# Second expert layer: the last block behind the loop, the gates' table behind the last gather, the first loads in another order

### What is the reference?

```python
# retention attention: q, k, v of shape (4, 8, 576, 64)
ret = (q @ k.T / 8) * Dmat                   # Dmat = gamma_h ** (i - j), zero above the diagonal
x = (ret @ v) as 2304 tokens x 512
# first layer, dense, width 1536
xn = x / sqrt(mean(x * x) + 1e-6) * rms_g
x = (silu(xn @ w_gate) * (xn @ w_val)) @ w_out
# second layer: 8 experts of width 1024, one of them for each token
e = argmax(x @ moe2_w_gate);  gate_w = softmax(x @ moe2_w_gate)[e]
eom = sigmoid(x @ moe2_w_output_gate)[e]
out = gate_w * eom * (relu(x @ w1[e]) @ w2[e])
```

### What was edited?

The loops on PE, ACT, DVE and POOL run over all blocks but the last, and the last block stands behind them as code of its own: it transposes no next tokens, splits no next weights, and makes its last down products in the order 0, 1 of step 6, then 0, 1 of step 7, then both of slot 2. The gates' one-hot columns are made after the last of the first gathers instead of in down step 7, and summed by 18 matmuls of their own (`match_gates`) after the first tokens are picked; `match_rest` then sums token numbers of the last six tiles only. In the first layer's second and third block m5 goes ahead of m1. For the first unit `qt` is loaded ahead of `kr` and `kt` ahead of `kdec`, and the first `decay_k` waits for `kr` alone. The block's gates are copied straight from the table rather than through `rec_next`.

```diff
@@ -417,8 +420,8 @@
             def load_mask(hp):
                 sp.dma_start(mask[:, hp, :], c_mask[:, hp, :]).then_inc(s_mask[hp], 16)
 
-            sp.dma_start(kr[:, 0].rearrange("p c d -> p (c d)"), plane(k_rows, 0)).then_inc(s_inkv[0], 16)
             sp.dma_start(qt[:, 0, :], plane(q_t, 0)).then_inc(s_inqk[0], 16)
+            sp.dma_start(kr[:, 0].rearrange("p c d -> p (c d)"), plane(k_rows, 0)).then_inc(s_kr0, 16)
             load_mask(0)
             sp.dma_start(decay[:, 0, :], c_decay[:, 0, :]).then_inc(s_decay[0], 16)
             for u in range(1, UNITS):
...
@@ -714,22 +717,21 @@
                     if last and f == 5:
                         gates()
                         pool.wait_ge(s_pad, 16 * FRESH)
-                    if last and f == 7:
-                        gate_columns()
                     if last and f == F1 - 4:
                         gather_first((0, 1))
                     if last and f == F1 - 3:
                         gather_first((2,))
 
 
+            gate_columns()
+
             def next_record(j):
                 columns = bass.ds(j * GROUPS + GROUPS, GROUPS)
-                nc.gpsimd.tensor_copy(rec_next[:, :, 0], tab_id[:, columns]).then_inc(s_rec, 1)
-                nc.gpsimd.tensor_copy(rec_next[:, :, 1].bitcast(F32), tab_gate[:, columns]).then_inc(s_rec, 1)
...
@@ -750,16 +752,18 @@
                         bounds_check=TOK - 1, oob_is_err=False).then_inc(s_out, 16)
 
             pool.wait_ge(s_plan, 1)
-            nb = pool.value_load(nblocks[0:1, 0:1], min_val=1, max_val=MAXB)
-            pool.wait_ge(s_tab, 4)
+            nb = pool.value_load(nblocks[0:1, 0:1], min_val=MINB, max_val=MAXB)
+            final = pool.value_load(nblocks[0:1, 1:2], min_val=MINB - 1, max_val=MAXB - 1)
+            pool.wait_ge(s_tab, 3)
             next_record(0)
             pool.wait_ge(s_ylate, 16 * FRESH)
             gather(0)
-            with pool.Fori(1, nb) as j:
+            with pool.Fori(1, final) as j:
                 scatter(j)
                 hold(pool, s_cur, j + 1)
                 next_record(j)
                 gather(j)
+            scatter(final)
             scatter(nb)
 
 
...
@@ -1091,8 +1095,12 @@
                 link(V.tensor_copy(id_low[:], ids[:, NCOL:2 * NCOL]))
                 V.scalar_tensor_tensor(out=tab_id[:, 0:NCOL], in0=ids[:, 0:NCOL], scalar=float(P),
                                        in1=id_low[:], op0=ALU.mult, op1=ALU.add).then_inc(s_tab, 1)
-                V.tensor_reduce(tab_gate[:, 0:NCOL], ids[:, PARTS_ID * NCOL:].rearrange("p (i c) -> p c i", i=PARTS_GATE),
-                                AX.X, ALU.add).then_inc(s_tab, 1)
+
+            def take_gates():
+
+                dve.wait_ge(s_gsum, 1)
+                parts = banks[0:GROUP, GATES, 0:PARTS_GATE * NCOL].rearrange("p (i c) -> p c i", i=PARTS_GATE)
+                V.tensor_reduce(tab_gate[:, 0:NCOL], parts, AX.X, ALU.add).then_inc(s_tab, 1)
 
             def pick_slots(g):
 
...
@@ -1212,25 +1221,30 @@
                                            in1=h2H[:, p, :].bitcast(F32), op0=ALU.max,
                                            op1=ALU.subtract).then_inc(s_h2L, 1)
                     gates = rec_cur[:, :, 1].bitcast(F32)
+                    if isinstance(j, int) and f == 1:
+                        take_gates()
                     if isinstance(j, int) and f == F2 - 1:
                         dve.wait_ge(s_tab, 4)
                         V.tensor_copy(rec_cur[:, :, 0], tab_id[:, 0:GROUPS])
                         V.tensor_copy(gates, tab_gate[:, 0:GROUPS]).then_inc(s_cur, 1)
                         tails_x(j, 1)
-                    elif f == F2 - 1:
+                    elif f == F2 - 1 and not last:
                         tails_x(j, 1)
                     elif f == 3 and not isinstance(j, int):
 
                         dve.wait_ge(s_out, j * (16 * GROUPS))
-                        dve.wait_ge(s_rec, j * 2)
-                        V.tensor_copy(rec_cur[:, :, 0], rec_next[:, :, 0])
-                        V.tensor_copy(gates, rec_next[:, :, 1].bitcast(F32)).then_inc(s_cur, 1)
-                    split_up(j, f + 2)
-                    split_down(j, f + 1)
+                        dve.wait_ge(s_rec, j)
+                        V.tensor_copy(rec_cur[:, :, 0], rec_next[:])
+                        V.tensor_copy(gates, tab_gate[:, bass.ds(j * GROUPS, GROUPS)]).then_inc(s_cur, 1)
+                    if not last or f + 2 < F2:
+                        split_up(j, f + 2)
+                    if not last or f + 1 < F2:
+                        split_down(j, f + 1)
 
             routed(0)
-            with dve.Fori(1, nb) as j:
+            with dve.Fori(1, final) as j:
                 routed(j)
+            routed(final, last=True)
 
 
         @block.scalar
...
@@ -1258,7 +1272,10 @@
             def decay_k(u):
 
                 p, hp = u % 2, u % PAIRS
-                act.wait_ge(s_inkv[p], (u // 2 + 1) * N_KV)
+                if u == 0:
+                    act.wait_ge(s_kr0, 16)
+                else:
+                    act.wait_ge(s_inkv[p], (u // 2 + p) * N_KV)
                 wait(act, s_upd, u - 1)
                 for e in range(2):
                     c = slice(e * HD, (e + 1) * HD)
...
@@ -1456,9 +1473,9 @@
             def plane0(x):
                 return x[0:1].rearrange("o p m -> (o p) m")
 
+            act.dma_start(kt[:, 0, :], plane0(k_t)).then_inc(s_inqk[0], 16)
             act.dma_start(kdec[:], c_kdec).then_inc(s_kdec, 16)
-            act.dma_start(kt[:, 0, :], plane0(k_t)).then_inc(s_inqk[0], 16)
-            act.dma_start(vr[:, 0].rearrange("p c d -> p (c d)"), plane0(v_rows)).then_inc(s_inkv[0], 16)
+            act.dma_start(vr[:, 0].rearrange("p c d -> p (c d)"), plane0(v_rows)).then_inc(s_vr0, 16)
             act.wait_ge(s_zero, 2)
             S.activation(one_sig[:], eps[:, 0:1], ACT.Abs_reciprocal_sqrt)
             act.wait_ge(s_kdec, 16)
...
@@ -1554,9 +1571,11 @@
 
             LAST_DOWN = {0: 3, 1: 5, 2: 6}
 
-            def scaled(j, g):
-
-                wait(act, s_down2, j * (F2 * GROUPS) + (F2 - 2) * GROUPS + LAST_DOWN[g])
+            FINAL_DOWN = {0: 3, 1: 4, 2: 6}
+
+            def scaled(j, g, last=False):
+
+                wait(act, s_down2, j * (F2 * GROUPS) + (F2 - 2) * GROUPS + (FINAL_DOWN if last else LAST_DOWN)[g])
                 S.activation(yo[:, g, :], banks[0:GROUP, g, :], ACT.Copy,
                              scale=rec_cur[:, g, 1:2].bitcast(F32)).then_inc(s_yo, 1)
 
@@ -1567,12 +1586,15 @@
                 high_y(i)
             heads_x(0, 0, FIRST_X)
             act.wait_ge(s_plan, 1)
-            nb = act.value_load(nblocks[0:1, 0:1], min_val=1, max_val=MAXB)
-            with act.Fori(0, nb) as j:
+            final = act.value_load(nblocks[0:1, 1:2], min_val=MINB - 1, max_val=MAXB - 1)
+            def hidden2(j, f):
+
+                wait(act, s_up, j * F2 + (f + 1))
+                S.activation(h2H[:, f % 2, :], banks[:, 3 + f % 2, 0:SLOTS], ACT.Relu).then_inc(s_h2H, 1)
+
+            with act.Fori(0, final) as j:
                 for f in range(F2):
-                    p = f % 2
-                    wait(act, s_up, j * F2 + (f + 1))
-                    S.activation(h2H[:, p, :], banks[:, 3 + p, 0:SLOTS], ACT.Relu).then_inc(s_h2H, 1)
+                    hidden2(j, f)
                     if f < F2 - 1:
                         heads_up(j, f + 2)
                         heads_down(j, f + 1)
@@ -1585,6 +1607,16 @@
                 scaled(j, 2)
                 heads_down(j, F2)
 
+            for f in range(F2):
+                hidden2(final, f)
+                if f + 2 < F2:
+                    heads_up(final, f + 2)
+                if f + 1 < F2:
+                    heads_down(final, f + 1)
+            hold(act, s_cur, final + 1)
+            for g in range(GROUPS):
+                scaled(final, g, last=True)
+
 
         @block.tensor
         def _(pe):
...
@@ -1841,20 +1875,30 @@
 
                 ids = banks[0:GROUP, COUNT, IDS]
                 pe.wait_ge(s_ids, 1)
-                pe.wait_ge(s_gcol, 3 * PARTS_GATE - 1)
-                for t in range(TILES):
-                    i0 = PARTS_ID if t < TILES - FRESH else 0
-                    i = mm(ids[:, i0 * NCOL:], in_rowB[:, t, :], id_colB[:, t, i0:].rearrange("p i c -> p (i c)"),
+                for t in range(TILES - FRESH, TILES):
+                    i = mm(ids, in_rowB[:, t, :], id_colB[:, t].rearrange("p i c -> p (i c)"),
                            start=False, stop=t == TILES - 1, skip_group_check=True)
                 i.then_inc(s_idsum, 1)
+
+            def match_gates():
+
+                pe.wait_ge(s_gcol, 3 * PARTS_GATE - 1)
+                pe.wait_ge(s_y, TILES)
+                for t in range(TILES):
+                    i = mm(banks[0:GROUP, GATES, 0:PARTS_GATE * NCOL], in_rowB[:, t, :], gate_colB[:, t].rearrange("p i c -> p (i c)"),
```

(79 more changed lines are left out.)

### Where does the old version spend its time?

How to read it: one execution, slowest core, us unless ns; L and a number is a source line. 1 busy time by engine, 2 the same in 40 slices (tenths; PEclk the granted TensorE clock), 3 DMA queues, 4 the chain that set the end, 5 groups by cost and what they waited for, 6 DMA issues and landing times.

```text
span 810.6 us, 15160 instructions
## 1 busy us (share of the span) xinstructions
PE 788.7 (97%) x5109; PEld 699.8 (86%) x5109; DVE 467.3 (58%) x815; ACT 436.4 (54%) x853; POOL 428.0 (53%) x434
## 2 busy tenths in 40 slices
PE   8998899999999999999999999999999999999996
PEld 7887798997889999688999977798888888888885
DVE  3489675674646767542666636654545545545553
ACT  3566655664665656466655525364554545545443
POOL 3579986796767788665787625820122112211221
PEclk9999999999999999999999999999999999999998
DMA  9984341223311241321124112254456455564553
GB/s 328 325 279 144 132 155 54 77 71 113 117 40 53 78 153 56 95 62 53 53 76 133 53 55 71 71 165 151 148 159 197 142 175 156 165 190 154 163 184 103
DMA packets 48268, 104.33 MB, mean 129 GB/s; under 512 B 6672, under 2 KB 8083, under 8 KB 47734
## 3 DMA queue, kind: packets, MB, share of 16 engines
q1 hardware_dynamic: 43702, 92.09, 35.0%
q0 software_dynamic: 4080, 10.92, 4.6%
q10 hardware_dynamic: 432, 0.63, 0.2%
HBM read 94.18 MB, written 11.80 MB: 131 GB/s over the span
## 4 chain that ended last, share of the span: by engine, by line
PE 85%; POOL 8%; issue 3%; DMA 1%; DVE 1%; ACT 1%; SPq 0%; POOLq 0%; DVEq 0%; ACTq 0%
PE banks L1709 10%; PE banks L1711 9%; PE banks L1710 9%; PE banks L1954 5%; PE banks L1952 5%; PE banks L1953 5%; PE banks L1771 5%; PE banks L1773 5%; PE banks L1772 5%; PE banks L1693 5%; PE banks L1695 5%; PE banks L1694 5%; POOL dL L605 2%; POOL AL L591 2%; PE banks L1808 2%
## 5 line engine op out<-in xcount | busy, mean ns | idle before, releaser
L1709 PE MATMUL banks<-BH,AH 128*128 128x384 f32 x504 | 170.4, 338 | 3.7 <-ACT p_m L1360 2.7
L1711 PE MATMUL banks<-BH,AL 128*128 128x384 f32 x504 | 168.5, 334 | 0.0
L1710 PE MATMUL banks<-BL,AH 128*128 128x384 f32 x504 | 168.5, 334 | 0.0
L1709 PEld LDWEIGHTS banks<-BH,AH 128*128 128x128 f32 x504 | 94.6, 188 | 10.8 <-issue 5.0
L591 POOL TENSOR_TENSOR AL<-s_ab,AH 128x1024 fp32r<-128x1024 f32 x36 | 88.4, 2455 | 25.0 <-ACT AH L1314 25.0
L1710 PEld LDWEIGHTS banks<-BL,AH 128*128 128x128 f32 x504 | 94.6, 188 | 0.1
L1711 PEld LDWEIGHTS banks<-BH,AL 128*128 128x128 f32 x504 | 94.6, 188 | 0.0
L747 POOL DMA_INDIRECT out<-yo,rec_cur x24 | 23.0, 957 | 131.6 <-ACT yo L1560 115.7
L1771 PE MATMUL banks<-dH,hidH 128*128 128x512 f32 x216 | 85.8, 397 | 3.2 <-POOL dL L605 2.3
L605 POOL TENSOR_TENSOR dL<-wraw,dH 128x256 fp32r<-128x256 f32 x72 | 62.3, 886 | 45.4 <-ACT dH L1330 45.2
L1772 PE MATMUL banks<-dL,hidH 128*128 128x512 f32 x216 | 84.4, 391 | 0.0
(11 more groups left out here) (206 smaller groups left out, 1680.6 us busy)
## 6 DMA issues: line engine op xcount, KB each, us to landing
wraw<-w_moe SPq DMA_DIRECT2D x168, 256.0 KB, 2.7
wraw<-w_moe SPq DMA_DIRECT2D x36, 512.0 KB, 3.5
vr<-v_rows SPq DMA_DIRECT2D x15, 320.0 KB, 4.6
qt<-q_t SPq DMA_DIRECT2D x16, 288.0 KB, 5.0
kt<-k_t SPq DMA_DIRECT2D x15, 288.0 KB, 4.4
kr<-k_rows SPq DMA_DIRECT2D x16, 256.0 KB, 3.4
hid<-w_out_t SPq DMA_DIRECT2D x3, 1024.0 KB, 7.6
y_rows<-y_sb SPq DMA_DIRECT2D x4, 768.0 KB, 6.7
```

Source lines behind the costliest of these rows:

```text
L1709: mm(to, wh, bh, start=first and k == 0, stop=False, skip_group_check=True)
L1710: mm(to, wh, bl, start=False, stop=False, skip_group_check=True)
L1711: i = mm(to, wl, bh, start=False, stop=k == 1, skip_group_check=True)
```

### How long did it take before?

| what | before |
|---|---|
| median of 3 runs | 811.57 us |
| profiled execution | 812.42 us, span 810.6 us |
| PE busy | 788.7 us, 97% of the span |
| DVE / ACT / POOL busy | 58% / 54% / 53% |
| chain that ended last | PE 85%, POOL 8%, issue 3%, DMA 1% |

### Did it help?

New time over old: 0.9932, so faster.

The changed kernel takes 807.01 us (median of 4 runs, 806.08 to 807.88) against 812.05 us before (median of 4); the ratio is 0.9932 with a 95% interval of 0.9914 to 0.995, so it is faster by 0.5 to 0.9%. The profiled execution of the changed kernel is the slowest of its four.

| what | before | after |
|---|---|---|
| time of the profiled execution | 812.42 us | 807.88 us |
| its span | 810.6 us | 805.6 us |
| PE busy | 788.7 us (97%) | 786.5 us (98%) |
| POOL busy | 428.0 us | 423.1 us |
| chain: PE / POOL | 85% / 8% | 87% / 6% |

The account below looks back on a forecast made before the run. TensorE, busy 97% of the span, was taken to bound the kernel; gains of 0.9 + 1.6 + 0.4 + 0.9 = 3.8 us led from 811.6 to about 807.8 us. Predicted 807.9 us, range 804.8 to 811.8 us.

Parts of the forecast that it names:

- Gates' table: Near the first layer's end: columns moved behind the gathers gain 1.6 us, shorter table sum 0.4 us or less.
- the two waits for the low weights: Near the first layer's end: TensorE's waits of 0.82 and 0.77 us go when GpSimd's gate columns move; 1.6 us gained.
- TensorE's shorter table sum: Six of 18 table matmuls stay, 18 go behind the picked tokens, partly hidden by waiting; nets 0.4 us or less.
- Product order in the first layer: Second and third block: m1 between m5 and m3 removes the 0.58 us wait in each; 0.9 us for both together.
- m1's consumer, now closer: First layer: m1's own consumer comes closer behind it, so only 0.9 us was taken for both 0.58 us waits.
- The end: Last block: two transpose sets leave TensorE's path; last of three scatters, following the first in its pitch, gains 0.9 us.
- each of the two sets of six transposes: Last block: each set leaves TensorE's path, 0.74 us as recorded but about 0.5 us of advance.
- the third scatter follows the first at GpSimd's pitch: At the end: first scatter starts from slot 0's sum, behind one transpose set; others follow, each about 1.3 us behind.
- The start: First loads: unit 0 may begin earlier, but that only lengthens the second unit's wait for its qt; nothing gained.
- The strongest way to the other side: Last block: leaving the loop stalls TensorE and feeders some microseconds, early m5 only swaps waits; about 814 us.

### Why was the prediction right, and which terms were mis-sized?

The prediction gave 807.9 us with a range of 804.8 to 811.8 us, from a sum of 3.8 us gained: nothing at the start, 0.9 us from the product order in the first layer, 2.0 us from the gates' table and 0.9 us at the end. The time measured is 807.01 us against 812.05 us before, ratio 0.9932 (0.9914 to 0.995). The sum of the terms was too small by a quarter. The waits that it named vanished and the work that it named left TensorE's path, but each of the three gains was larger than its term. The chances leaned the other way: 0.50 for a change within 0.5% against 0.42 for the faster one that came, whose interval ends at 0.5%. Part of the nearness is luck. From the first layer on, the profiled executions differ by 5.9 us (728.1 against 722.2), and not by 3.8; a start of the first layer that came 0.94 us later in this one execution, and 0.5 us more outside the span, took back 1.4 us of that.

**The main cause is that GpSimd no longer makes the gates' columns ahead of the weights that TensorE waits for.** With the gates' table alone as before, the changed kernel took 809.14 us and its second layer started 2.6 us later; of the 5.0 us that the span lost in all, this is the largest part. That it is GpSimd's order and not TensorE's work was shown by moving only GpSimd's columns back, with TensorE's matmuls as in the changed kernel: 811.11 us, ratio to before 0.9984 (0.9968 to 1.0), and 3.5 us lost up to the second layer. In that run TensorE waited 2.17 us for the low part of the weights in place of none in the changed kernel.

Term by term:

- *Gates' table, forecast 2.0 us, measured 2.6 us.* The prediction had the mechanism, but split it wrongly: 1.6 us for the two waits for the low weights (0.82 and 0.77 us), and 0.4 us for TensorE's shorter table sum. The table sum of 1.39 us and the 0.20 us ahead of it lay in the shadow of the same delay: when only the sum was short and GpSimd's columns stayed early, the sum took 0.46 us and the wait behind it 2.17 us instead of 0.82. The release of GpSimd is worth 3.53 us, and the gate matmuls behind the picked tokens, recorded at 1.18 us, cost 0.95 us of it (3.53 less the 2.58 us that the whole part is worth).
- *Product order in the first layer, forecast 0.9 us, measured 1.7 us.* The step that failed is the guess that m1's consumer, now closer, would take back some of the two waits of 0.58 us. It took back nothing: no wait took the old one's place. Each wait cost more than its 0.58 us, since the first matmul behind it was longer too (0.44 us against 0.34). With m1 ahead of m5 again the kernel took 809.70 us, and the products came 0.70 us later behind the first of the two waits, 1.56 us behind the second and 1.67 us in the down products that follow; 0.04 us more counted from the start of the first layer.
- *The end, forecast 0.9 us, measured 1.3 us at the last scatter.* The prediction took each of the two sets of six transposes as about 0.5 us of TensorE's advance, and let the last scatter gain by way of the first slot's sum, behind one set only. When both were put back, with the old order of the down products, they cost TensorE 0.58 and 0.60 us, and the third scatter lost 1.30 us. The forecast that the third scatter follows the first at GpSimd's pitch holds for the changed kernel (797.99, 799.23, 800.48). It does not hold before the change: the reading that each starts about 1.3 us behind the one before is wrong for the second, which starts 1.64 us behind the first (802.27, 803.91, 805.18) because it waits 0.67 us for ScalarE's second slot. So both sets of transposes stood ahead of the last scatter, and not one only.
- *The start, forecast nothing, not resolved.* The reasoning that an earlier first unit only lengthens the wait for the second unit's `qt` holds: the wait went from 1.13 to 2.00 us. But the load did not keep its time: the scores started at 10.00 to 10.37 us in six traces with the new order and at 9.85 and 9.98 us in two with the old, and the profiled execution of the changed kernel began its first layer 0.94 us later than the one before. Whether that is the order's doing is not shown: with the old order in the changed kernel the time was 807.58 us, not to be told from 807.01 us, and its four spans (804.4 to 806.5 us) lie no lower than the changed kernel's (803.9 to 805.6 us). Issuing the third unit's loads 1.7 us later didn't bring the `qt` forward (10.37 us), so why it came later in these traces is open.
- *The strongest way to the other side, a stall on leaving the loop, about 814 us:* it did not come. From the first product of the second layer to the first of the last three up matmuls it is 255.85 us before (541.16 to 797.01, all in the loop) and 255.86 us after (537.79 to 793.65, with the exit in between). The Trainium skill, in "Runtime: NRT & Kernel Launch", section "Instruction fetch mechanics", says that a taken branch to a target outside the pages at hand stalls for their fetch. No such stall is seen on TensorE on this way out of the loop into some new code.

In the span the ledger closes: +0.94 at the start, -1.75 in the first layer (1.7 of it the product order), -2.56 at the table, -1.16 in the last block, -0.17 to the last scatter and -0.3 behind it make the 5.0 us. The profiled time fell by 4.5 us only (812.42 to 807.88): outside the span there were 1.8 us before and 2.3 us after. That is no chance of one execution: it was 1.8 to 1.9 us in all timed executions of the kernel before, and 2.2 to 2.5 us (once 3.8) in all of the changed kernel and of its variants. So about 0.4 us of the gain is given back outside the span, a term that the prediction did not have. All of these keep the last block as code of its own behind the loop, which no run put back, so the cause is open.

### What carries over to other kernels?

When the bounding engine waits briefly for a helper, look at all that the helper does ahead of that work, and at the small jobs of the bounding engine just before the wait: they may be hidden in the same delay, and shortening them brings nothing while moving the helper's job brings the whole. "Perfetto Trace Analysis" of the Trainium skill, section "Optimization Strategy", gives the way (find the gaps of the engine in the regime of interest and what releases them); here gaps of 0.82 and 0.77 us led to a gain of 3.5 us gross. Undo each part of a combined change alone, and compare the start of the same instruction in two traces: that tells parts of 0.5 us apart where medians scatter by 1 us. Take only the stretch that the part touches: the stretch ahead of it may differ by itself from one execution to the next, here by up to 1.6 us at the end of attention.

### What did the runs show of the hardware that was not expected?

- Attention's code, alike in all eight kernels but for the order of the first loads, had a granted clock of 0.66 or 0.70 from 10 to 15 us in seven traces and of 1.00 in one. In all of them TensorE had just stood still for a load: 2.07 us in that one, 1.13 to 2.03 us in the others. The 16 score matmuls took 2.08 us in the changed kernel and 1.16 us in that one. "TensorE: Matmul & The Clock Gate" of the Trainium skill, section "What's actually happening", says that the state depends on how busy the array has recently been and that the effect varies between runs; the traces agree with the second: waits of 2.03 and 2.07 us were followed by a clock of 0.66 in one and of 1.00 in the other.
- Three scatters of 112 rows start 1.25 us apart on GpSimd when nothing holds them, though each is recorded at 0.94 us, and the first one starts 0.9 us after ScalarE has finished its rows (797.09 to 797.99 us in the changed kernel).
- GpSimd's three products for the gates' columns took 4.60 us in down step 7 and 5.18 us behind the gathers, for the same shapes. It cost TensorE nothing, as they are needed only at 536 us.
- VectorE's operations took longer beside these columns. The same operation took 1.83 us beside them and 0.56 us without them, first in the kernel before, then in the changed one:

```profile
514.29 1.83 DVE L965 TENSOR_TENSOR hidL<-hid,hidH 128x384 fp32r<-128x384 f32 x1 [0.24 <-ACT hidH L1337]
```

```profile
513.50 0.56 DVE L969 TENSOR_TENSOR hidL<-hid,hidH 128x384 fp32r<-128x384 f32 x1
```

Behind the gathers the columns stand beside three other operations of VectorE (`yL`), which took 5.38 us together where a single one takes 0.69 us.
